# The end of a loop turn reordered: sink products, solu transposes, and the copy of the attended rows

## What was changed

On ScalarE the copy of the attended rows (`move_x`) now stands ahead of the first copy of the solu transposes (`move_lT(t, 0)`), which was ahead of it. On TensorE the sink products follow the value products directly, and the two groups of solu transposes follow one another after them; before, the first group stood between value and sink products. VectorE's order (`lT_lower(t, 0)`, then `x_low`) is as it was, and so are the turns ahead of the loop.

```diff
@@ ScalarE, iteration
                     move_pt(t + 1, 1)
                     move_sinks(t + 1)
-                if moe:
-                    move_lT(t, 0)
                 if att:
                     move_x(t + 1)
                 if moe:
+                    move_lT(t, 0)
                     move_lT(t, 1)
@@ TensorE, iteration
                     for p in range(HP):
                         pv(a, p, par)
+                    sinks(a)
                 if moe:
                     flip_solu(t, 0)
-                if att:
-                    sinks(a)
-                if moe:
                     flip_solu(t, 1)
                 if att and not (t == NT - 2):
                     qk(a + 1, 0, 1 - par, (i + 1) % NQ)
```

## The computation

```python
# attention: B=4, H=8, S=768, D=64; 4 sink columns, window 128
scores = scale * np.matmul(q, k.transpose(0, 1, 3, 2))
keep = is_sink | in_window
scores = np.where(keep, scores, -1000000000.0)
a = np.exp(scores - max); a = a / (sum(a) + 1e-9)
x = matmul(a, v)                       # as 3072 rows of 512
# solu block: w_in 512x1024, w_out 1024x512
h = x @ w_in
solu = h * softmax(h)
ln = (solu - mu) / np.sqrt(var + 1e-06) * g_ln
x = ln @ w_out
# top-1 experts: 8 of them, w1 512x1024, w2 1024x512
expert_idx = np.argmax(x @ w_gate, axis=1)
out[mask] = gate_w[mask, None] * (np.maximum(x[mask] @ w1[e], 0.0) @ w2[e])
```

## Where the time went without the edit

| | |
|---|---|
| time, median of 3 runs | 840.92 us (840.71 to 841.0) |
| profiled execution, its own time | 840.17 us |
| its span in the profile | 838.5 us |
| TensorE matmuls busy | 807.7 us (96%) |
| VectorE busy | 487.7 us (58%) |
| ScalarE busy | 440.4 us (53%) |
| GpSimd busy | 431.4 us (51%) |
| chain that ended last: TensorE, VectorE, ScalarE, GpSimd | 85%, 5%, 3%, 3% |

### Its profile

How to read it: one execution, slowest core, us unless ns; L and a number is a source line. 1 busy time by engine, 2 the same in 40 slices (tenths; PEclk the granted TensorE clock), 3 DMA queues, 4 the chain that set the end, 5 groups by cost and what they waited for, 6 DMA issues and landing times.

```text
span 838.5 us, 16749 instructions
## 1 busy us (share of the span) xinstructions
PE 807.7 (96%) x5091; PEld 682.9 (81%) x5092; DVE 487.7 (58%) x1592; ACT 440.4 (53%) x1034; POOL 431.4 (51%) x585
## 2 busy tenths in 40 slices
PE   7879999999999999999999999999999999999995
PEld 5669888888888888888888878888788888888884
DVE  6697787888778888778886662324424232322120
ACT  6765666665556666556655534445636342532221
POOL 7866885777758777588863613040714030310000
PEclk7999999999999999999999999999999999999999
DMA  9522223222232322223114786263837161011110
GB/s 337 213 81 65 90 99 110 96 77 78 77 101 90 120 84 77 86 77 97 57 39 147 254 263 192 65 205 136 277 102 228 52 232 40 25 50 38 44 38 22
DMA packets 38256, 95.64 MB, mean 114 GB/s; under 512 B 4909, under 2 KB 6957, under 8 KB 38192
## 3 DMA queue, kind: packets, MB, share of 16 engines
q1 hardware_dynamic: 30000, 74.88, 27.0%
q0 software_dynamic: 4160, 12.61, 3.9%
q10 hardware_dynamic: 4032, 7.37, 3.0%
HBM read 80.14 MB, written 15.76 MB: 114 GB/s over the span
## 4 chain that ended last, share of the span: by engine, by line
PE 85%; DVE 5%; ACT 3%; POOL 3%; issue 2%; DMA 1%; ACTq 0%; POOLq 0%; SPq 0%; DVEq 0%
PE HB L1788 17%; PE XB L1636 16%; PE HB L1607 15%; PE bank L1811 13%; PE bank L1817 6%; PE bank L1545 3%; PE bank L1797 3%; PE bank L1567 2%; PE bank L1569 2%; PE bank L1530 2%; PE bank L1531 2%; PE HB L1653 2%; DVE LTl L1144 2%; PE bank L1770 1%; ACT LTh L793 1%
## 5 line engine op out<-in xcount | busy, mean ns | idle before, releaser
L648 POOL DMA_INDIRECT out<-yr,ids x28 | 28.4, 1013 | 212.0 <-ACT yr L967 203.7
L731 ACT ACTIVATE prob<-prob,nmax 128x260 f32<-128x260 f32 (+1 forms) x192 | 93.3, 489 | 58.0 <-DVE nmax L1063 57.9
L1409 DVE TENSOR_TENSOR hTl<-bank,hTh 128x512 fp32r<-128x512 f32 x54 | 36.7, 690 | 138.9 <-ACT hTh L961 136.1
L638 POOL TENSOR_TENSOR WL<-est,WH 128x1024 fp32r<-128x1024 f32 x24 | 58.5, 2467 | 56.3 <-ACT WH L843 56.2
L533 POOL TENSOR_SCALAR prob<-prob,rinv 128x132 f32<-128x132 f32 (+1 forms) x188 | 69.0, 379 | 34.9 <-DVE rinv L1082 24.7
L529 POOL TENSOR_TENSOR prob<-prob 128x256 f32<-128x256 f32 x80 | 59.7, 746 | 52.3 <-ACT prob L731 51.8
L955 ACT ACTIVATE hbuf<-HB 128x512 f32<-128x512 f32 x54 | 32.2, 597 | 83.1 <-PE HB L1788 83.1
L1237 DVE TENSOR_TENSOR WL<-est,WH 128x1024 fp32r<-128x1024 f32 x40 | 49.7, 1276 | 44.6 <-ACT WH L843 44.4
L1063 DVE CUSTOM_DVE_ANT_0 prob<-bank,mask 128x260 f32<-128x260 f32 (+1 forms) x192 | 70.0, 401 | 3.5 <-PE bank L1531 2.6
L843 ACT CAST WH<-est 128x1024 fp32r<-128x1024 f32 x64 | 63.2, 1045 | 15.0 <-issue 12.9
L967 ACT ACTIVATE yr<-bank,gates 128x512 f32 (+1 forms) x28 | 19.3, 688 | 95.5 <-PE bank L1817 95.4
(11 more groups left out here) (207 smaller groups left out, 2044.0 us busy)
## 6 DMA issues: line engine op xcount, KB each, us to landing
est<-w SPq DMA_DIRECT2D x64, 512.0 KB, 4.8
kraw<-kT SPq DMA_DIRECT2D x24, 528.0 KB, 3.7
qraw<-qT SPq DMA_DIRECT2D x24, 512.0 KB, 4.6
xs<-routed ACTq DMA_DIRECT2D x28, 257.0 KB, 2.8
vt<-v SPq DMA_DIRECT2D x24, 256.0 KB, 2.6
routed<-padrow SPq DMA_DIRECT2D x8, 257.0 KB, 4.1
wst<-w_in SPq DMA_DIRECT2D x4, 512.0 KB, 7.0
parked<-w_outT SPq DMA_DIRECT2D x4, 512.0 KB, 9.1
```

Source lines behind the costliest of these rows:

```text
L731: act.activation(prob[:, h, scored(a)], prob[:, h, scored(a)], ACT.Exp, bias=nmax[:, h:h + 1], scale=-1.0, accum_out=esum[:, h, 0:1]).then ...
```

## Expected

The prediction took the chain from solu transposes through ScalarE's copy and VectorE's subtraction to the next tile's first product as the bound. 19 x 0.48 = 9.1 us on 840.9 gave about 850.0, stated as 849.7 us, range 847.5 to 851.0.

## Timing with the edit

Change in run time: +0.65%.

The changed kernel takes 846.28 us (median of 4 runs, 845.94 to 846.66) against 840.96 us of the kernel before on the same chip (4 runs, 840.71 to 841.21). The ratio is 1.0065, 95% interval 1.0051 to 1.0078.

What follows compares the result with a forecast made beforehand.

Steps and rivals of the forecast that it cites:

- 0.48 us a turn: On TensorE, sink products ahead of the first solu transposes make the transposed half, and the next tile's first product, 0.48 us later.
- The allowance for turns near the start: Some turns near the start may have another bound and hide their share, so the range leans a little low.
- The two don't add: ScalarE's earlier copy of the attended rows, 0.48 us, fills just the time in which TensorE's transposes are late.
- The three turns without sinks: Of the loop's 22 turns, three whose tile has no sinks have an early attended copy anyway and should lose nothing.
- all else in a turn hangs on that first product, so nothing later gives the time back: After the next tile's first product on TensorE, nothing in the turn recovers the delay, so 19 turns lose 0.48 us each.
- the one gap in a turn: TensorE always has work in the steady loop except about 0.3 us ahead of the next token tile's first product.
- the number of changes of kind on TensorE: Claimed to stay the same under TensorE's new order, with no work removed.
- The forecast of about 835 us: If the next tile waited for the attended copy, closing the 0.3 us gap saves 5.7 us: 835.2 us; faster by over 0.2%: 0.04.

## Review

### Why the prediction was right in direction and wrong in size

**The main cause of the slowdown** is that the first group of solu transposes now runs behind the sink products. The chain from those transposes through their copy on ScalarE and the subtraction on VectorE to the next tile's first product had no slack before, as the prediction read. From the value products to that first product it took 4.10 us and takes 4.59 to 4.60 us now, in each of the 19 turns that have sink products. The forecast had 0.48 us a turn, 9.1 us in all; the loop's traces have 9.4 us. The allowance for turns near the start that might hide their share, for which the range leaned low, was not needed: none did. TensorE's idle time there went from 3.2 to 12.3 us. With TensorE's new order alone the kernel took 846.04 us, the same as the whole change's 846.28 us within the runs' spread.

**"The two don't add" was right.** The copy of the attended rows fills the time in which the transposes are late. ScalarE's new order without TensorE's would have cost far more: that kernel took 853.89 us, because the copy of the transposed half then waits behind a copy that waits for the sink products.

**The three turns without sinks** were forecast to lose nothing. Behind the value products they took 3.72 to 3.75 us before and 3.72 to 3.74 us after.

**The step that failed** was the sentence that "all else in a turn hangs on that first product, so nothing later gives the time back". It had two errors. TensorE had not only the one gap in a turn: later there was another wait, for the normalised probabilities of one head. And GpSimd's work does not hang on the first product, so it moved 0.51 us ahead relative to it. That took apart a collision: in twelve turns before, an 8-column comparison on VectorE (0.23 us by itself) lasted 0.61 to 0.78 us, to the end of a GpSimd product that had begun at most 0.15 us earlier. The masking of scores stood behind it, and through exponent and normalisation the last of four transposes on TensorE. After the change the comparison took 0.23 to 0.35 us in those turns. The stretch from the first product to the value products became shorter by 4.0 us in these twelve turns together. The loop's traces then add up: 9.4 us of cost, less 4.0 us, plus 0.4 us in other turns, is 5.8 us (414.82 - 408.98). The profiled spans differ by 5.7 us and the medians by 5.3 us.

That this collision is the cause, and not GpSimd's own order, was shown by moving only the comparison on VectorE. The kernel before fell from 840.85 to 835.72 us. The changed kernel with the same move took 845.78 us. The two are 10.1 us apart by the medians, 9.1 us by the profiled executions and 9.3 us in the loop, where 9.1 us were forecast for the change.

**A smaller slip.** The forecast also held that the number of changes of kind on TensorE, from one sort of product to another, stays the same. It falls by one in a turn with sink products, as the two groups of solu transposes now follow one another. That gave nothing back: from the first value product to the next tile's first score product it was 3.22 us before and is 3.26 us now.

**Why it was missed.** The timeline puts the four transposes into one row, and its mark for idle time is only for the time ahead of a row. The row's own 0.97 us, where a group without a wait has 0.60 to 0.64 us, was the sign, and so was the fourth transpose standing apart in the chain of waits; the rows of TensorE's weight loads in the same trace name the wait outright, 0.21 us for GpSimd's probabilities. The held comparison too counts as busy time of VectorE, not as a wait.

**The forecast of about 835 us** for the opposite case needed the copy of the attended rows to be what the next tile waited for. It was not: in both kernels the chain goes through the copy of the transposed half (LTh) and the subtraction behind it (LTl).

**What stays open.** Two of the twelve turns, those that begin at 106.14 and 309.63 us in the changed kernel, still have a long transpose group there (0.70 and 0.74 us) with a comparison of 0.23 and 0.25 us, and gave back only 0.19 and 0.05 us. In them VectorE stood idle for 0.28 and 0.25 us ahead of the masking, and the profile names no wait. The same turns of the kernels with one half of the change show it too, and moving the comparison took it away. Its cause is not known.

### What to carry to other kernels

A delay put on one chain shifts engines against each other, so before saying that nothing gives the time back, list what hangs on another point of the turn and look for instructions whose own duration varies from turn to turn. A group of several instructions whose time is above that of its like can have a wait inside it, and for TensorE the rows of the weight loads can name it. And where two engines' orders both change, work out each half alone: here one half costs nothing with the other and 13 us without it.

### What the runs showed of the hardware

A VectorE comparison of 128x8 from f32 to bf16, with both tensors in SBUF, ended 0.02 to 0.04 us behind the end of the GpSimd instruction that had begun before it, whenever that one was still to last over 0.3 us, in all 36 such cases of the six traces: 0.64 us beside a product of 0.73 us, 0.45 us beside the last 0.41 us of a subtraction of 1.30 us, and 0.23 us with nothing beside it. In the turn of the kernel before that begins at 86.44 us, where it began 0.12 us ahead of the GpSimd product, it took 0.23 us. The Trainium skill has this in the page "SBUF — State Buffer", section "Who interferes with whom": the two engines share a port pair, whichever issues first has it for its whole instruction while the other stands still, and a `tensor_scalar` can be one of the VectorE instructions that use it. The traces agree, with the 0.64 us beside the 0.23 us.

Not all of VectorE's instructions are held: a maximum over eight columns and a one-column `tensor_scalar` beside the 1.30 us subtraction of GpSimd kept their 0.17 and 0.16 us, as in the trace of the kernel before (start, us, instruction), where that subtraction ran from 271.11 to 272.41:

```profile
271.76 0.17 DVE L1155 MAX8 lgst<-lgst 128x8 f32<-128x8 f32 x1
271.96 0.16 DVE L1157 TENSOR_SCALAR lgst<-lgst 128x1 f32<-128x1 f32 x1
```
